# Attention and two MLPs on one core: some transposes, head tasks and score pieces at other places of the interleaving

**Profile.** The page is one execution under the profiler, slowest core; times in us unless marked ns, Lnnn a source line. Parts: engine busy times, 40 slices in busy tenths (PEclk is TensorE's granted clock), DMA queues, the critical chain, the costliest instruction groups (busy, mean ns, idle before and its releaser), DMA issues.

```text
span 783.0 us, 14024 instructions
## 1 busy us (share of the span) xinstructions
PE 768.9 (98%) x5553; PEld 742.1 (95%) x5553; DVE 552.9 (71%) x703; ACT 356.2 (45%) x965; POOL 276.5 (35%) x248
## 2 busy tenths in 40 slices
PE   8999999999999999999999999999999999999997
PEld 7899999999999999899999999999999999899996
DVE  4667989999989799979880158656676564854562
ACT  4777674554754546654453567451123110511103
POOL 6666923448822448523362322444000000000000
PEclk9999999999999999999999999999999999999999
DMA  8991420142300325102000223240022000220002
GB/s 169 284 284 48 105 61 2 31 101 52 96 16 16 102 46 131 32 1 62 1 31 1 81 85 90 74 137 1 2 81 81 1 1 21 81 61 2 1 1 80
DMA packets 53256, 49.95 MB, mean 64 GB/s; under 512 B 23520, under 2 KB 44800, under 8 KB 52424
## 3 DMA queue, kind: packets, MB, share of 16 engines
q1 hardware_dynamic: 50756, 48.47, 23.1%
q10 hardware_dynamic: 2436, 0.60, 0.4%
HBM read 37.70 MB, written 11.21 MB: 62 GB/s over the span
## 4 chain that ended last, share of the span: by engine, by line
PE 91%; ACT 3%; DMA 2%; DVE 1%; POOL 1%; issue 1%; SPq 0%; ACTq 0%; DVEq 0%
PE PS L786 28%; PE PS L788 27%; PE PS L787 27%; PE PS L1033 2%; PE PS L828 2%; DMA out<-late 1%; PE PS L811 1%; PE PS L819 1%; ACT qkT L1259 1%; PE PS L835 1%; DMA WOr<-q 1%; PE PS L909 1%; PE PS L918 1%; PE PS L952 1%; POOL XS L2138 1%
## 5 line engine op out<-in xcount | busy, mean ns | idle before, releaser
L2203 POOL TENSOR_TENSOR G<-g,G 128x288 fp32r<-128x288 f32 x128 | 143.2, 1120 | 224.1 <-ACT G L1303 223.9
L786 PE MATMUL PS<-G,WO 128*128 128x288 f32 x512 | 155.1, 303 | 0.6 <-ACT x2s L1310 0.3
L787 PE MATMUL PS<-G,WO 128*128 128x288 f32 x512 | 151.2, 295 | 0.0
L788 PE MATMUL PS<-G,WO 128*128 128x288 f32 x512 | 150.8, 295 | 0.0
L786 PE MATMUL PS<-XS,WI 128*128 128x288 f32 x480 | 146.1, 304 | 0.0
L787 PE MATMUL PS<-XS,WI 128*128 128x288 f32 x480 | 141.9, 296 | 0.0
L788 PE MATMUL PS<-XS,WI 128*128 128x288 f32 x480 | 141.8, 295 | 0.0
L1298 ACT ACTIVATE PS<-PS 128x288 f32<-128x288 f32 x128 | 50.9, 398 | 129.0 <-PE PS L788 114.2
L786 PEld LDWEIGHTS PS<-G,WO 128*128 128x128 f32 x512 | 96.4, 188 | 2.4 <-POOL G L2203 1.0
L787 PEld LDWEIGHTS PS<-G,WO 128*128 128x128 f32 x512 | 97.1, 190 | 0.0
L788 PEld LDWEIGHTS PS<-G,WO 128*128 128x128 f32 x512 | 96.8, 189 | 0.0
(11 more groups left out here) (236 smaller groups left out, 1578.6 us busy)
## 6 DMA issues: line engine op xcount, KB each, us to landing
x_scratch<-x2s SPq DMA_DIRECT2D x8, 576.0 KB, 5.6
late<-x_scratch SPq DMA_DIRECT2D x12, 384.0 KB, 4.1
out<-late SPq DMA_DIRECT2D x15, 256.0 KB
qk<-q SPq DMA_DIRECT2D x6, 576.0 KB, 5.5
qk<-k SPq DMA_DIRECT2D x3, 1152.0 KB, 9.1
vb<-v SPq DMA_DIRECT2D x3, 1152.0 KB, 7.5
WOr<-moe_w_out SPq DMA_DIRECT2D x6, 512.0 KB, 7.1
WIr<-moe_w SPq DMA_DIRECT2D x19, 128.0 KB, 2.3
```

The source lines that it names most:

```text
L786: mm(dst, wt(HI), xt_(HI), start=first, stop=False, skip_group_check=onto)
L787: mm(dst, wt(HI), xt_(LO), start=False, stop=False, skip_group_check=onto)
L788: return mm(dst, wt(LO), xt_(HI), start=False, stop=last, skip_group_check=onto)
L2203: Q.tensor_tensor(G[:, s % NGR, LO], g32[:, s % 2], G[:, s % NGR, HI].bitcast(f32), ALU.subtract).then_inc(g_ready, 1)
```

**Old kernel.**

| | before |
|---|---|
| time, median of 3 | 784.49 us |
| profiled execution | 784.75 us, span 783.0 us |
| PE busy | 768.9 us (98%) |
| DVE busy | 552.9 us (71%) |
| ACT busy | 356.2 us (45%) |
| POOL busy | 276.5 us (35%) |
| PE on the chain that ended last | 91% of the span |
| mean granted TensorE clock | 0.996 |

**Task.**

```python
# q, k, v: (4 batches, 8 heads, 576 tokens, 64), fp32
q_d, k_d, v_d = (x.reshape(B, H, 144, 4, D).mean(axis=3) for x in (q, k, v))
out_up = repeat(softmax(scale * q_d @ k_d.T) @ v_d, 4, axis=2)      # pooled attention
out_local = softmax(where(|i - j| < 4, scale * q @ k.T, -1e9)) @ v  # band of 7 keys
x = (out_up + out_local) as (2304 tokens, 512)
x = maximum(x @ w_in, 0) ** 2 @ w_out                # 512 -> 2048 -> 512
x = maximum(maximum(x @ w1, x @ w2), x @ w3) @ w_out2   # 512 -> 768 -> 512
```

**Patch.** Batch 2's first three `x` tasks move from (3, 10, 1), (3, 11, 1), (3, 12, 1) to (3, 11, 0), (3, 11, 3), (3, 12, 2). Batch 3's heads start two places later, at (4, 13, 1). In batch 0, `qF` 2 and 3 and all `kF` tasks and the first scores of the second half (`S` 3) move by one place. In batches 2 and 3 VectorE does six pieces of the second chunk's scores, in place of four, between scaling the pooled output and adding it.

```diff
-    HEADS_AT = {1: (1, 1, 0), 2: (2, 15, 3), 3: (4, 12, 3)}
+    HEADS_AT = {1: (1, 1, 0), 2: (2, 15, 3), 3: (4, 13, 1)}
     X_AT = {1: [(1, 12, 2), (1, 13, 0), (1, 13, 2), (2, 8, 2), (2, 9, 0), (2, 9, 2)],
-            2: [(3, 10, 1), (3, 11, 1), (3, 12, 1), (4, 5, 3), (4, 6, 1), (4, 6, 3)],
+            2: [(3, 11, 0), (3, 11, 3), (3, 12, 2), (4, 5, 3), (4, 6, 1), (4, 6, 3)],
             3: [(5, 12, 3), (5, 13, 3), (5, 14, 3), (6, 9, 1), (6, 10, 1), (6, 11, 1)]}
 
-    SECOND_AT = [((0, 0, 0), ("qF", 0)), ((0, 0, 0), ("qF", 1)), ((0, 0, 2), ("qF", 2)), ((0, 0, 3), ("qF", 3)),
-                 ((0, 1, 1), ("kF", 0)), ((0, 1, 2), ("kF", 1)), ((0, 1, 3), ("kF", 2)), ((0, 2, 0), ("kF", 3)),
-                 ((0, 2, 2), ("S", 3)), ((0, 3, 3), ("ps", 2)), ((0, 4, 3), ("P", 3)), ((0, 5, 0), ("pt", 2)),
+    SECOND_AT = [((0, 0, 0), ("qF", 0)), ((0, 0, 0), ("qF", 1)), ((0, 0, 3), ("qF", 2)), ((0, 1, 0), ("qF", 3)),
+                 ((0, 1, 2), ("kF", 0)), ((0, 1, 3), ("kF", 1)), ((0, 2, 0), ("kF", 2)), ((0, 2, 1), ("kF", 3)),
+                 ((0, 2, 3), ("S", 3)), ((0, 3, 3), ("ps", 2)), ((0, 4, 3), ("P", 3)), ((0, 5, 0), ("pt", 2)),
...
                 for part in range(len(OD_PARTS)):
                     scale_pooled(b, part)
-                run(seg, 5 if b == 1 else 4)
+                run(seg, 5 if b == 1 else 6)
                 add_pooled(lo)
```

**Forecast.** TensorE, busy for 98% of the span, was taken to bound the kernel. The terms 1.5 + 3.2 (1.6 wait, 1.6 clock) + 0.3 = 5.0 us lead from 784.5 to about 779.6 us; predicted 779.7 us, range 777.0 to 783.3.

**After the run.** Run time stayed within half a per cent, down by 0.37%.

| | before | after |
|---|---|---|
| time, median of 20 runs | 783.29 us (781.31 to 790.54) | 780.21 us (779.13 to 787.87) |
| ratio, with its 95% interval | | 0.9963 (0.9946 to 0.998) |
| profiled execution | 784.75 us, span 783.0 us | 787.87 us, span 786.1 us |
| mean granted clock of it | 0.996 | 0.988 |

The change takes 3.1 us off the median, 0.4%. Single executions far above the others of their kernel (of 793.16, 1065.35 and 1928.6 us, all of one experiment) are left out of the ratios. The profiled execution of the kernel after is not a typical one: it is the longest of its 20, and TensorE ran at half clock from 27 to 44 us in it, over the moved transposes of batch 0 and ahead of everything else that the change moves.

The account below looks back on a forecast made before the run.

Parts of the forecast that it names:

- the base: The time of the kernel before from which the forecast gain was taken: 784.5 us.
- A gain of over 0.5%: For the whole kernel: faster by over 0.5%, chance 0.58, against 0.36 for within 0.5% and 0.06 for slower.
- The x tasks' wait: Batch 2's first x task waits 1.51 us for the pooled output's addition; moved later, that wait should go: 1.5 us.
- The head task's wait: Batch 3's first head task waits 1.64 us for ScalarE's copies into qkT; moved later, it arrives as they end: 1.6 us.
- the later tasks of the batch: Batch 3's later heads: their addition is some 10 us ahead of the x tasks, so the shift should cost nothing.
- The clock behind that wait: Behind batch 3's head stall, clock 0.66 over 5 us; without the stall it should stay up: 1.6 us, less certain.
- The transposes: Batch 0's second-half transposes wait 0.39 us for a bank and a little more behind it; spreading them gives perhaps 0.3 us.

**Why the kernel became faster, and why by less than forecast.**

The kernel is bound by TensorE (98% busy), and the change takes two of its waits away while it adds no matmul. That is the main cause of the 3.1 us, from 783.29 to 780.21 us, and the greater part of it is one move: with batch 3's heads alone at their later place the kernel took 780.64 us against 782.86 us (ratio 0.9966). The wait of TensorE for ScalarE's copies into qkT went from 1.64 us to 0.22 us in that trace. A slow stretch of the clock behind that wait, which a part of the executions had, went with it.

The forecast was 779.7 us, made of about 5.0 us taken from 784.5 us. That it came within about 0.5 us of the measured time is in part luck: the gain was put too high by 1.9 us and the base by 1.2 us, and the two errors cancel. A gain of over 0.5% was held the most likely, and it did not come.

- **The x tasks' wait, 1.5 us forecast.** The mechanism held: with the x tasks and the score pieces alone moved, the wait was 0 and no other came. The size was that of one execution. The wait ends with an addition that itself waits for a DMA, and in five traces in which the x tasks stood at their old places it was 1.5, 0.5, 1.3, 1.0 and 1.1 us, 1.1 us on average. With this part alone the median fell by 1.3 us (781.58 against 782.86 us, without three runs of 793.16 us and more), at a ratio of 0.9989 whose interval holds no change as well (0.9959 to 1.002). In time this part is not shown by itself.
- **The head task's wait, 1.6 us forecast.** Right but for a rest: 1.64 us fell to 0.22 us with that move alone, and the later tasks of the batch made no new wait. The change as a whole showed none there.
- **The clock behind that wait, 1.6 us forecast.** This step failed: that the clock stays up without the wait was right, and the price of one fall too (0.66 granted over 5 us, 5 x 0.34 = 1.7 us), but the fall was taken for something that every execution pays. Of 62 runs of the kernel before, 20 had a mean granted clock of 0.996 or 0.997, which means a fall, 27 had 0.999 or more, which means none (median 782.10 us), and 12 had 0.998, which a fall gives, but also a slow clock behind TensorE's last matmul, where it costs nothing. So the fall comes in 20 to 32 of 62 executions and costs 0.5 to 0.9 us on average (a few more runs, with a much longer slow stretch, can't be sorted). The profiled one was among those with a fall. Of the 54 runs of the four kernels in which the head task had its later place, the changed kernel among them, one was under 0.998, and its trace has no fall there. With the wait filled by 14 transposes that nobody reads, in a bank that was free, none of 12 runs was under 0.998, where four were to be expected.
- **What that fall depends on is not the idle time alone.** With the same 14 transposes behind the idle time, which stayed at 1.67 us, none of 12 runs was under 0.998 either. In a trace that kept a wait of 1.70 us ahead of the head task the clock stayed at 1.00; in another, with a wait of 1.62 us, it fell as before, and in the two kernels of these traces 4 of 24 runs had 0.995 to 0.997. The wait with the head task right behind it makes the fall possible and not certain; what decides is open.
- **The transposes, 0.3 us forecast.** Wrong in sign by the traces. The moved transposes lose a wait of 0.25 us, keep one of 0.39 us and bring one of 0.64 us ahead of the pooled scores. These kept their place, while the first scores of batch 0's second half, whose exponentials must free the bank, came later by a place. From the first step's products to the transposes of these exponentials the stretch grew from 17.51 to 17.94 us, 0.43 us. The whole runs can't show so little: without this part the change took 779.99 us, with it 780.21 us.
- **The base.** 784.5 us was the median of three runs; that of 20 is 783.29 us.

Worked out anew for executions whose clock stayed up: 1.1 (x tasks) + 1.4 (heads, 1.64 to 0.22) - 0.4 (transposes) = 2.1 us; measured 782.10 - 780.13 = 2.0 us (27 and 13 runs at 0.999 or more). The executions with the slow stretch add 0.5 to 0.9 us, together 2.6 to 3.0 of the 3.1 us.

The two more score pieces carry none of it that shows: with four pieces in place of six the changed kernel took 779.64 us. They fill idle time of VectorE, which didn't set TensorE's pace there once the x tasks stood later.

On the clock, the Trainium skill ("TensorE: Matmul & The Clock Gate", Part 1) says that the clock gate follows how busy the engine has been of late, and that the number of slow matmuls at a kernel's start varies from run to run. The runs here show such a variation in the middle of a kernel: the same program had the slow stretch in 20 to 32 of 62 runs and, with the wait filled, no sure case in 12.

What stays open, besides what decides on the fall: what brings the other, rarer one at 27 us, which gave up 8.6 us of clock in the profiled execution of the kernel after. It followed a wait of 0.91 us for GpSimd's sums of v there, and one of 0.94 us in the trace with the moved transposes alone, but the kernel with the filled wait had one of 0.95 us and kept its clock.

**What to carry to other kernels.**

Where TensorE is nearly always busy, each wait that is left is worth its own length, and moving the waiting task behind work that is ready takes it away: read by how much it must move from the row that ends the wait. Before a slow clock or the length of a wait goes into a sum, ask whether more than one execution shows it: the mean clocks of the single runs tell how often, once the time behind the last matmul is taken out of them, and a wait that ends with a DMA can vary by much of its own length (0.5 to 1.5 us here). When a task is moved later and a task behind it needs the same bank, look at that one too: here the wait turned up at the first task that wasn't moved. A median over few runs hides what single runs did, so look at those far above the rest before it is read.

**What the runs showed of the hardware.**

- TensorE's clock fell to half for 3.4 us, about 1.1 us behind an idle time of 1.64 and of 1.62 us, in two traces; each fall took 1.7 us (0.66 granted over 5 us). In three other places with idle times of 1.51, 1.67 and 1.70 us the clock stayed at 1.00. By the mean clocks, 20 to 32 of 62 executions of one program had such a fall.
- Behind TensorE's last matmul the granted clock falls in some executions and not in others (0.71 over the last 4.6 us of one, 1.00 over the last 4.0 us of another). This took up to 0.0017 off the mean clock of a run in the traces here and cost no time.
- The way of a small tensor through DRAM and back (od_scratch to odg) ended up to 1 us apart from execution to execution: VectorE idled 2.32 and 1.33 us for it in kernels that are the same up to there.
- Transposes of a 128 x 128 identity issued every 0.12 us (14 in 1.69 us) while ScalarE copied another bank. In the bank that ScalarE was copying the same 14 waited 1.67 us for it.
